# Attention by head pairs: order of two ScalarE copies, and tiles of the router's VectorE steps

### Which function is being tuned?

```python
def _attn_ref(q, k, v, tau):
    scale = 1.0 / np.sqrt(q.shape[-1])
    scores = scale * np.matmul(q, k.transpose(0, 1, 3, 2))
    thresh = np.max(scores, axis=-1, keepdims=True) - tau
    scores = np.where(scores >= thresh, scores, -1000000000.0)
    scores = scores - np.max(scores, axis=-1, keepdims=True)
    attn = np.exp(scores)
    attn = attn / (np.sum(attn, axis=-1, keepdims=True) + 1e-09)
    return np.matmul(attn, v).astype(np.float32)

def _moe_ref(x, w_gate, w_noise, noise, w1, w2):
    ...
    logits = x @ w_gate
    noise_scale = np.log1p(np.exp(x @ w_noise))
    noisy_logits = logits + noise_scale * noise
    top2 = np.argpartition(-noisy_logits, 2, axis=1)[:, :2]
    ...
            out[mask] += top2_w[mask, k, None] * (h @ w2[e])
    ...

def _moe2_ref(x, w_in, w_out):
    h = x @ w_in
    g = np.where(h > 0.0, h, alpha * (np.exp(np.minimum(h, 0.0)) - 1.0))
    return (g @ w_out).astype(np.float32)
```

### What was edited?

In odd tiles ScalarE does the copy to pt before the one to ot. The semaphore that counts both is the same, so TensorE's thresholds change with it: the transposes of an even tile wait for the count without its last copy, the one to ot; the readers of ot and the gate product beside an even tile, which waited for the first of the two copies, wait for both. On VectorE the router's steps 0 to 10 move from tiles 24, 26, 27, 28 and 29 to tiles 22 to 28, and the rank tile and steps 11 to 14 move two tiles ahead. The first router exponential moves with them from tile 24 to 22, the second from 30 to 29.

```diff
--- before.py
+++ after.py
@@ -247,9 +247,9 @@
         PART_AT = X_AT + 2
         GATE_AT = PART_AT + 4
         G_DONE = GATE_AT + 2 * (NT - 1)
-        RANK_AT = G_DONE + 12
-        EXP_AT, GAP_AT = 24, 30
-        assert G_DONE <= EXP_AT + 1 and RANK_AT <= 36 and TILES == 40
+        RANK_AT = G_DONE + 10
+        EXP_AT, GAP_AT = 22, 29
+        assert G_DONE <= EXP_AT + 1 and RANK_AT <= 34 and TILES == 40
         LOG1P = [2.000000007877749, 0.6666631593507906, 0.4002485372356232, 0.2796141883332212, 0.28174657270344106]
 
         names = """carried const0 consts ld_const tau_ld chain exp_less_1
@@ -542,13 +542,13 @@
                     if route and PART_AT <= t <= PART_AT + 2 * (NT - 1) and (t - PART_AT) % 2 == 0:
                         act.wait_ge(sm["part_done"], CREDIT + (b - 1) * NT + (t - PART_AT) // 2 + 1)
                         copy(gate_t[:, (t - PART_AT) // 2, :], ps[:, O_BANK, 2 * P:3 * P], "gate_ev")
+                    copy(pt[:, at % 3, :, 0:r], ps[:, T_BANK, :].rearrange("p (k r) -> p k r", k=KB)[:, :, 0:r], "ev_done")
                     if at > 2 and at % 2 == 1:
                         u = (at - 3) // 2
                         both = slice(sums_of(u), NT + 1, NT - sums_of(u))
                         copy(ot[:, both, :], ps[:, O_BANK, 0:2 * P].rearrange("p (a r) -> p a r", a=2), "ev_done")
                     elif at % 2 == 1:
                         copy(ot[:, NT, :], ps[:, O_BANK, P:2 * P], "ev_done")
-                    copy(pt[:, at % 3, :, 0:r], ps[:, T_BANK, :].rearrange("p (k r) -> p k r", k=KB)[:, :, 0:r], "ev_done")
 
                 if not route:
                     exp(0)
@@ -717,7 +717,7 @@
             add.then_inc(sm["zero_x"], 1)
 
             STEPS, RANK_STEP = 15, 12
-            STEPS_AT = {24: [0], 26: [1, 2], 27: [3, 4, 5], 28: [6, 7, 8], 29: [9, 10], 35: [12, 13], 36: [11], 37: [14]}
+            STEPS_AT = {22: [0], 23: [1], 24: [2], 25: [3, 4], 26: [5, 6], 27: [7, 8], 28: [9, 10], 33: [12, 13], 34: [11], 35: [14]}
 
             def bc(x):
                 return x.unsqueeze(2).to_broadcast([P, NT, NE])
@@ -1111,7 +1111,7 @@
                         router_beside(t)
                     u = back_at(at)
                     if u is not None:
-                        pe.wait_ge(sm["ev_done"], CREDIT + evicted(2 * u + 3) + 1)
+                        pe.wait_ge(sm["ev_done"], CREDIT + evicted(2 * u + 4))
                         back([beside(at)[:, a, SUM_AT:SUM_AT + DH] for a in range(2)], u)
                     for half in range(2):
                         cols = slice(half * HALF, (half + 1) * HALF)
@@ -1125,7 +1125,7 @@
 
                     pe.wait_ge(sm["mask_done"], CREDIT + b * TILES + t + 1)
                     at = b * TILES + t
-                    pe.wait_ge(sm["ev_done"], CREDIT + evicted(at))
+                    pe.wait_ge(sm["ev_done"], CREDIT + evicted(at) - (at % 2 == 0 and at > 0))
                     for k in range(KB):
                         lo = k * P + at % 2 * KTAIL
                         tr = pe.transpose(ps[:, T_BANK, k * P:(k + 1) * P], weights_of(at)[:, lo:lo + P], ident[:, :])
@@ -1164,7 +1164,7 @@
                     if t % 2 == 1 and (t > 1 or route):
                         times_v((b * TILES + t - 3) // 2)
                     if route and PART_AT <= t <= PART_AT + 2 * (NT - 1) and (t - PART_AT) % 2 == 0:
-                        pe.wait_ge(sm["ev_done"], CREDIT + evicted(b * TILES + t - 1) + 1)
+                        pe.wait_ge(sm["ev_done"], CREDIT + evicted(b * TILES + t))
                         gate_parts(ps[:, O_BANK, 2 * P:3 * P], b - 1, (t - PART_AT) // 2)
                     transpose(t)
                 if not more:
```

### What does the profiler show before the change?

One profiled execution on the slowest core, in us unless ns is written; L12 is line 12 of the kernel. 1 busy time (PEld: TensorE's weight loads), 2 busy tenths in 40 slices (PEclk: granted clock), 3 DMA queues, 4 the chain that ended last, 5 costly groups with the idle time before them and its releaser, 6 DMA issues.

```text
span 1361.1 us, 24677 instructions
## 1 busy us (share of the span) xinstructions
PE 1262.9 (93%) x7661; PEld 1051.6 (77%) x7662; DVE 926.9 (68%) x2161; ACT 464.9 (34%) x871; POOL 416.8 (31%) x367
## 2 busy tenths in 40 slices
PE   4999989899847999999999999998799999999999
PEld 3778778678735887787877878876699999989897
DVE  4887887887964989898898888944434343434332
ACT  2767667567621222222221212212132222222222
POOL 6544455454142324415144251404510101010000
PEclk9999999999978999999999999999899999999999
DMA  6645545556044464756547566406310101101000
GB/s 192 182 141 162 160 147 155 161 159 187 10 151 148 144 194 145 242 191 191 185 154 233 185 201 199 153 31 209 109 44 26 38 31 32 37 23 46 24 0 24
DMA packets 86380, 171.67 MB, mean 126 GB/s; under 512 B 11184, under 2 KB 38064, under 8 KB 86320
## 3 DMA queue, kind: packets, MB, share of 16 engines
q0 software_dynamic: 25776, 79.70, 18.2%
q1 hardware_dynamic: 28432, 67.31, 15.8%
q10 hardware_dynamic: 32112, 23.87, 6.0%
HBM read 143.28 MB, written 27.53 MB: 125 GB/s over the span
## 4 chain that ended last, share of the span: by engine, by line
PE 73%; DVE 11%; DMA 8%; issue 3%; POOL 3%; ACT 1%; ACTq 1%; DVEq 0%; POOLq 0%; SPq 0%
PE ps L1131 5%; PE ps L1303 5%; PE ps L1285 5%; PE ps L1301 5%; PE ps L1286 5%; PE ps L1302 5%; PE ps L1287 5%; DMA xb<-x_routed 5%; PE ps L1240 4%; PE ps L1242 4%; PE ps L1227 4%; PE ps L1229 4%; PE ps L1241 4%; PE ps L1228 4%; PE ps L1152 4%; PE ps L1120 3%
## 5 line engine op out<-in xcount | busy, mean ns | idle before, releaser
L953 DVE STREAM_TRANSPOSE ps<-ps 32x256 f32<-32x256 f32 x656 | 305.0, 465 | 13.5 <-PE ps L1229 3.3
L396 POOL TENSOR_TENSOR w_lo<-w_raw,w_hi 128x1024 fp32r<-128x1024 f32 x80 | 191.9, 2405 | 199.5 <-DMA w_hi<-chunks 128.3
L804 DVE TENSOR_REDUCE row_max<-ps 128x1 f32<-128x576 f32 x160 | 120.7, 754 | 62.7 <-PE ps L1121 61.5
L1240 PE MATMUL ps<-w_hi,ht_hi 128*128 x344 | 137.9, 401 | 8.0 <-DVE ht_lo L962 8.0
L532 ACT ACTIVATE e_sb<-ps,stat,exp_scale 128x576 f32<-128x576 f32 x160 | 133.6, 835 | 31.8 <-DVE stat L817 31.8
L1020 DVE TENSOR_SCALAR g_raw<-ex 128x384 f32<-128x384 f32 x96 | 38.3, 399 | 149.9 <-ACT ex L658 149.9
L1227 PE MATMUL ps<-w_hi,xb_hi 128*128 x344 | 136.8, 398 | 3.7 <-DVE xb_lo L946 3.7
L1242 PE MATMUL ps<-w_hi,ht_lo 128*128 x344 | 137.2, 399 | 0.0
L1229 PE MATMUL ps<-w_hi,xb_lo 128*128 x344 | 136.5, 397 | 0.0
L1241 PE MATMUL ps<-w_lo,ht_hi 128*128 x344 | 135.8, 395 | 0.0
L1228 PE MATMUL ps<-w_lo,xb_hi 128*128 x344 | 135.3, 393 | 0.0
(11 more groups left out here) (193 smaller groups left out, 2331.8 us busy)
## 6 DMA issues: line engine op xcount, KB each, us to landing
w_raw<-chunks SPq DMA_DIRECT2D x80, 512.0 KB, 3.8
w_hi<-chunks POOLq DMA_DIRECT2D x16, 2048.0 KB, 12.4
xb<-x_routed ACTq DMA_DIRECT2D x176, 64.0 KB, 2.7
y_routed<-y_sb ACTq DMA_DIRECT2D x43, 256.0 KB, 2.4
k_raw<-k SPq DMA_DIRECT2D x32, 288.0 KB, 3.3
q_pair<-q POOLq DMA_DIRECT2D x32, 288.0 KB, 4.0
k_hi<-k POOLq DMA_DIRECT2D x32, 288.0 KB, 4.8
w_hi<-chunks POOLq DMA_DIRECT2D x16, 512.0 KB, 6.2
```

Of the source, the lines that this page charges most:

```text
L396: nc.gpsimd.tensor_tensor(w_lo[:, col], w_raw[:, s, :], w_hi[:, col].bitcast(F32), ALU.subtract).then_inc(sm["chunk_lo"], 1)
L953: tr = nc.vector.transpose(ht[32 * c:32 * c + 32, :, rows], h_banks(par)[rows].rearrange("p n (k c i) -> p (n k) c i", c=4, i=32)[:, :, c, :])
L1240: pe.matmul(ps[:, Y_BANK, :], ht_hi[:, k, :], w_hi[:, at], start=(k == 0), stop=False)
```

### How fast was the old version?

| | us |
|---|---|
| time, median of 3 runs (lowest to highest) | 1360.13 (1357.36 to 1362.05) |
| the profiled execution's own time | 1362.71 |
| its span | 1361.1 |
| TensorE busy (share of the span) | 1262.9 (93%) |
| VectorE busy | 926.9 (68%) |
| ScalarE busy | 464.9 (34%) |
| GpSimd busy | 416.8 (31%) |

### What happened to the run time?

The kernel now needs 0.6% less time.

Beside each other on one chip the kernel before took 1361.49 us (median; 1356.27 to 1367.38) and the changed kernel 1352.88 us (1344.39 to 1358.82). The ratio is 0.994, with a 95% interval of 0.992 to 0.996: faster by 8.2 us, between 5.4 and 10.9. One execution of the kernel with the router's steps moved alone (1567.58 us, granted clock 0.75, against 1357 to 1365 us in the other eleven) was in a slow state and is left out of its ratio.

The account below looks back on a forecast made before the run. In attention TensorE and VectorE were taken as nearly balanced, with VectorE waiting for scores outside the router's steps. From 1360.1 us, 2.5 for the swap and 2.5 for the router's steps came off, giving 1355 us, range 1349.5 to 1360.5.

Parts of the forecast that it names:

- The swap: Attention, after odd tiles: T_BANK is free some 0.28 us earlier after 80 tiles, counted as 2.5 us saved.
- capped at the 5.5 us: Attention: the copy order can save at most the 5.5 us that TensorE's transposes wait for the copy to pt.
- The other bound, 80 x 0.28 = 22 us: Attention: 80 tiles times the 0.28 us head start, 22 us, which the prediction rejected as the ceiling.
- VectorE was expected to be next: Attention: where TensorE's wait for pt ends, VectorE often limits next, so 2.5 us of 5.5 us was counted.
- The router's steps: Router tiles of attention: VectorE's steps spread from tiles 26 to 29 over 22 to 28, counted as 2.5 us saved.
- a diluted burst and a clock that falls less: Crowded router tiles: smaller pauses and fewer clock falls recover 2.5 us of 8.5 us lost clock; the burst remains.
- Indices two tiles earlier: End of the kernel: earlier indices should shorten nothing, since the last batch's routing sets the end.
- The way to end slower: Router tiles: clock low one stretch longer in three batches, about 3 x 1.7 us more, 1365 us; slower by over 0.3%: 0.10.

### Why was the prediction right, and which of its terms was not?

The forecast was 1355 us (1349.5 to 1360.5), 5.1 us below the kernel before. Measured were 1352.88 against 1361.49 us, 8.2 us less by the ratio of 0.994. Direction and range held, on the chip's own baseline too. The size of the swap did not: it gave about three times what was forecast, and the sum stayed inside an 11 us wide range that was not made for such an error.

**Main cause.** ScalarE copies the transposed weights before the outputs in odd tiles, so TensorE's transposes of the next even tile, which wait only for the weights copy now, start 0.28 us earlier in a typical tile (0.45 us after the start of the last score matmul before, 0.17 us after the change). With the swap alone the kernel took 1355.67 us against 1364.97 us (ratio 0.9943), and 1356.25 against 1363.39 us in a second comparison (0.995). With the swap, but a wait for both copies, it took 1361.85 against 1364.97 us (0.9988, no difference clear of noise), and the 40 tiles of the first batch, which have no router work, went back from 78.3 to 81.3 us (81.4 us in the kernel before). Taking the early start away thus takes the gain away.

**The swap was forecast at 2.5 us, capped at the 5.5 us that the waits name as TensorE waiting for pt.** That cap is the step that failed. By the ratios the swap alone gave 7.8 and 6.8 us; by tiles, in the traces of the full change and of the swap alone, it gives 3.1 to 4.0 us in the first batch and 3.7 to 4.3 us in tiles 0 to 22 of the three other batches together, 6.8 to 8.3 us. The named wait holds only part of the delay: where the transposes start 0.28 us sooner, the profile had 0.15 us of idle time before them, since it counts from the end of the matmul before, and without the wait the transposes start 0.12 us before that end. The rest stood as idle time of the transposes' weight loads under "issue": 25.4 us over attention before and 13.8 us after; in the first batch 8.0 us before, 2.7 after, 7.3 with the wait put back. The other bound, 80 x 0.28 = 22 us, was far too high, because only some tiles wait for pt: in tiles 12 to 22, where TensorE has the gate products as well, of batches 1 and 2 the mask starts of the two kernels keep their distance to 0.02 us. There TensorE waits for a third ScalarE copy, of the router's transposed rows (xr_t), which follows both others in either order: in the kernel before pt is ready at 135.66 us, the third copy ends at 135.94, the gate products that read it begin at 135.97 and the transposes behind them at 136.32 us.

**VectorE was expected to be next where TensorE's wait ends.** It was so only in the router tiles, where VectorE is idle for 4.8 of 127.3 us in the trace of the change, and where the kernel with the swap alone took no less time than the one before. In the other tiles VectorE still waits for scores (over all of attention 33.6 us, after 47.1 us in the kernel before), so nearly all of the earlier starts came through: in the first batch they add up to 4.2 us over its even tiles, and the batch is 4.0 us shorter.

**The router's steps were forecast at 2.5 us.** Moved alone they gave 3.8 us by the ratio (0.9972, interval 0.995 to 0.9993), near the forecast's size. On top of the swap they gave 1.6 us (1354.62 against 1356.25 us), which the intervals do not tell from nothing. Whether the two add is open: the ratios alone multiply to 0.9915, and the change has 0.994, with intervals that do not part them. That this term came out near its size is in part luck, as its reason shows.

**The reason given for that term, a diluted burst and a clock that falls less, was half of it.** Lost clock (length times the missing share of the clock) is 8.5 us before and 5.1 us in one trace of the change, 6.8 us in another, but it is no measure of the time: with the steps moved alone it fell to 1.7 us, and the router tiles took 128.6 us where they took 129.1. What the forecast left out is GpSimd. The router's short VectorE steps, 0.2 us each, lengthen to over 1 us when GpSimd subtracts at the same time; TensorE starves, and its clock was seen to fall to 1.2 GHz for 10 us. Both traces of the swap alone show this badly (router tiles 134.8 and 135.4 us, before 129.1), both traces of the full change less (127.3 and 130.7). With GpSimd's subtractions for q and k cut from 576 to 16 columns, the swap alone had 127.1 us in these tiles. Moving the steps did not avoid GpSimd: there were 6 steps of more than half a microsecond before, 5.3 us together, and 8 or 9 in the three traces with the steps moved, 7.7 to 10.5 us. But there they cost less than in the swap alone, which had 11.4 and 11.6 us of them in fewer tiles: that speaks for the dilution that was forecast, though it rests on one or two traces of each kernel. How often each kernel meets the bad phase in executions without a profile is not shown.

**Indices two tiles earlier were said to shorten nothing at the end.** That held as far as the traces tell: from the last mask to the end it is 982.0 us before and 980.8 us after, and kernels that differ from these only within attention range from 980.1 to 984.1 us.

**The way to end slower, a clock low for longer in each batch (1365 us), did not come.** With the steps spread over more tiles, the lost clock was 5.1 and 6.8 us in the two traces of the change, less than the 8.5 us before, and the router tiles took 127.3 and 130.7 us (129.1 us before).

### What carries over to other kernels?

When one engine does two copies in a row and only one of them frees what the critical engine waits for, do that one first and wait for its count alone; the product of tiles and copy time bounds the gain from above, a count of named waits may bound it too low, so look at the start-to-start distance in one typical tile, and at the weight loads' idle time too. Check where the critical engine arrives late anyway: there nothing is won. And before moving small VectorE steps, look at what GpSimd does in those microseconds.

### What did the runs show of the hardware?

A short VectorE step that combines two SBUF tensors, started beside a GpSimd subtraction on SBUF, lasts until that subtraction ends. In the kernel after, a step with one input tensor (TENSOR_SCALAR) shows it too, VectorE first, then GpSimd:

```profile
242.09 1.23 DVE L736 TENSOR_SCALAR r<-r 128x40 f32<-128x40 f32 x1
```

```profile
241.87 1.40 POOL L423 TENSOR_TENSOR q_pair<-q_raw,q_pair 64x576 fp32r<-64x576 f32 x1
```

It ends at 243.32 us, the subtraction at 243.27. Not every short step is held. A reciprocal takes 0.40 us beside a subtraction or not, and the two-input step right behind it is held (VectorE, then GpSimd, kernel after):

```profile
150.20 0.40 DVE L737 RECIPROCAL r<-r 128x40 f32<-128x40 f32 x1
150.64 0.91 DVE L738 TENSOR_TENSOR r<-r 128x40 f32<-128x40 f32 x1
```

```profile
150.09 1.41 POOL L423 TENSOR_TENSOR q_pair<-q_raw,q_pair 64x576 fp32r<-64x576 f32 x1
```

The reductions of the router (L764, 0.18 to 0.19 us) are not held either. The mask, which reads scores from PSUM beside one tile in SBUF, is not held: the one at 241.36 us, beside the subtractions from 240.50 and 241.87 us, takes 0.81 us, and the longest of 160 takes 819 ns.

The Trainium skill, page "SBUF — State Buffer", section "SBUF: two separate sides", says that VectorE and GpSimd share a pair of ports as an exclusive lock for a whole instruction, and that it concerns VectorE operations with two SBUF inputs or in a two-port mode; by that rule, the two-input steps that were held and the reciprocal, the reductions and the mask that were not agree with these traces. In which mode the single-input TENSOR_SCALAR step ran, no trace says.

TensorE's clock followed the starvation: in the swap alone TensorE was busy 2.16 and 3.14 of 5 us from 255 and 260 us, with a granted clock of 1.00 and 0.99, then 1.44 of 5 us from 265 us, with a granted clock of 0.50, and it was still at 0.50 in the next 5 us, in which TensorE was busy throughout.
